# Attention scores from 64-partition products, a tile's two banks in the two halves of the TensorE array

**Profile.** How to read it: one execution, slowest core, us unless ns; L and a number is a source line. 1 busy time by engine, 2 the same in 40 slices (tenths; PEclk the granted TensorE clock), 3 DMA queues, 4 the chain that set the end, 5 groups by cost and what they waited for, 6 DMA issues and landing times.

```text
span 1100.0 us, 16727 instructions
## 1 busy us (share of the span) xinstructions
PE 1080.9 (98%) x5952; PEld 913.2 (83%) x5952; DVE 642.3 (58%) x1484; ACT 400.7 (36%) x734; POOL 337.0 (31%) x398
## 2 busy tenths in 40 slices
PE   6999999999999999999999999999999999999998
PEld 6777777777789999888888888899998888888886
DVE  6999998999674545545444677634334334334332
ACT  4778777877644322322322322211111111111111
POOL 5888887888964000000000375600000000000000
PEclk9999999999999999999999999999999999999999
DMA  6754565554260000000000023100001001001001
GB/s 142 173 128 107 126 152 116 116 113 101 69 211 1 1 1 1 1 1 1 1 1 1 20 95 96 59 1 1 29 1 29 1 1 39 1 1 36 4 1 38
DMA packets 103777, 55.35 MB, mean 50 GB/s; under 512 B 63888, under 2 KB 93584, under 8 KB 103696
## 3 DMA queue, kind: packets, MB, share of 16 engines
q1 hardware_dynamic: 102512, 53.99, 19.9%
q10 hardware_dynamic: 1184, 0.30, 0.1%
HBM read 30.93 MB, written 4.72 MB: 32 GB/s over the span
## 4 chain that ended last, share of the span: by engine, by line
PE 93%; DVE 3%; issue 1%; ACT 1%; DMA 1%; POOL 0%; SPq 0%; ACTq 0%; DVEq 0%; POOLq 0%
PE ps_h L1100 35%; PE ps_y L1126 35%; PE ps_scores L998 7%; PE ps_o L1079 7%; PE ps_pt L1012 5%; DVE neg_max L793 2%; PE ps_rem L931 2%; PE ps_rem L1017 1%; PE ps_scores L939 1%; DMA qk_raw<-in_k_dram 0%; DVE x_halves L882 0%; ACT turned L624 0%; DVE prob L809 0%; DVE act_out L836 0%; DVE x_halves L875 0%
## 5 line engine op out<-in xcount | busy, mean ns | idle before, releaser
L1100 PE MATMUL ps_h<-x_halves,w_late 128*128 128x512 f32 (+1 forms) x1440 | 316.0, 368 | 0.0
L1100 PEld LDWEIGHTS ps_h<-x_halves,w_late 128*128 128x128 f32 x1440 | 263.7, 188 | 36.2
L685 ACT ACTIVATE act_out<-ps_h 128x512 f32<-128x512 f32 (+1 forms) x80 | 44.4, 555 | 330.5 <-PE ps_h L1100 328.9
L1126 PE MATMUL ps_y<-g_hi,w_late 128*128 128x512 f32 (+1 forms) x480 | 146.3, 367 | 0.0
L1126 PE MATMUL ps_y<-w_late,g_hi 128*128 128x512 f32 x432 | 142.2, 390 | 0.0
L840 DVE TENSOR_TENSOR act_out<-ps_h,act_out 128x512 f32<-128x512 f32 (+1 forms) x80 | 51.0, 638 | 144.7 <-ACT act_out L685 144.7
L846 DVE CAST g_hi<-act_out 128x512 fp32r<-128x512 f32 (+1 forms) x160 | 75.9, 474 | 90.4 <-PE ps_y L1126 87.2
L678 ACT ACTIVATE act_out<-ps_h,neg_one 128x512 f32<-128x512 f32 (+1 forms) x80 | 51.7, 647 | 197.4 <-PE ps_h L1100 197.4
L849 DVE TENSOR_TENSOR g_lo<-act_out,g_hi 128x512 fp32r<-128x512 f32 (+1 forms) x160 | 119.4, 746 | 5.5
L635 ACT ACTIVATE expd<-ps_scores,neg_max 128x576 f32<-128x576 f32 x144 | 102.0, 741 | 53.2 <-DVE neg_max L793 53.2
L470 POOL TENSOR_SCALAR prob<-prob,row_inv 128x576 f32<-128x576 f32 x144 | 105.7, 745 | 40.7 <-DVE row_inv L825 36.7
(11 more groups left out here) (93 smaller groups left out, 1519.4 us busy)
## 6 DMA issues: line engine op xcount, KB each, us to landing
k_stack<-k_stack SPq DMA_DIRECT2D x60, 144.0 KB, 2.5
w_raw<-in_moe_w_in_dram SPq DMA_DIRECT2D x24, 256.0 KB, 2.9
w_raw<-in_moe_w_out_dram SPq DMA_DIRECT2D x24, 256.0 KB, 3.1
qk_raw<-in_k_dram SPq DMA_DIRECT2D x32, 144.0 KB, 3.0
out_dram<-xy SPq DMA_DIRECT2D x18, 256.0 KB, 3.0
qk_raw<-in_q_dram SPq DMA_DIRECT2D x30, 144.0 KB, 3.5
v_keys<-in_v_dram SPq DMA_DIRECT2D x32, 128.0 KB, 2.4
q_stack<-q_low SPq DMA_DIRECT2D x45, 64.0 KB, 2.0
```

The lines of the kernel that those rows point to most:

```text
L1100: last = nc.tensor.matmul(ps_h[:, c % 2, 0:width], w_in_block(w, c, kt), x_halves[:, x, kt, 0:width], start=kt == 0 and (w, x) == (0, 0), ...
L1126: last = nc.tensor.matmul(o, stays, moves, start=c == 0 and (w, g) == (0, 0), stop=c == NC - 1 and (w, g) == (1, 0))
```

**Starting point.**

| | before |
|---|---|
| time, median of 3 | 1101.18 us |
| time of the profiled execution | 1101.8 us |
| its span | 1100.0 us |
| TensorE busy | 1080.9 us (98%) |
| VectorE busy | 642.3 us (58%) |
| chain of waits: TensorE's share of the span | 93% |
| chain of waits: score products, line 998 / line 939 | 7% / 2% of the span |
| one full-height score product, 128 x 288 (median) | 294 ns |
| one half-height score product, 64 x 288 (median) | 438 ns |

**Computes.**

```python
scores = scale * np.matmul(q, k.transpose(0, 1, 3, 2))      # 4 batches x 8 heads, 576 x 64 each
thresh = np.max(scores, axis=-1, keepdims=True) - tau
scores = np.where(scores >= thresh, scores, -1000000000.0)
scores = scores - np.max(scores, axis=-1, keepdims=True)
attn = np.exp(scores)
attn = attn / (np.sum(attn, axis=-1, keepdims=True) + 1e-09)
x = np.matmul(attn, v)                                      # regrouped to 2304 x 512
# then twice: h = x @ w_in (512 x 2048), g = f(h), x = g @ w_out (2048 x 512)
```

**Patch.** Every score product is now made over 64 partitions, with one q part against one k part, four terms (high-high, high-low, low-high, low-low) for each bank. One bank's products lie on partitions 0 to 63 and the other's on 64 to 127, and they alternate instruction by instruction. Each q half has to lie on both partition halves ("near" where it was made, "far" where a DMA copies it), and k needs its other half copied only for the keys of one bank. GpSimd splits both heads of a pair in one operation over 128 partitions: one for high and two for low, of k and of q each, six in all instead of nine. The parts of even pairs are kept in `x_halves`, those of odd pairs in `halves_odd`; the copies of the first pair's k by GpSimd go away.

```diff
-    QW = S + REM
+    QW = S + 2 * REM
+    KW = HALF + REM
...
-    NSPLIT = 9
+    K_MOVES, Q_MOVES = 4 * 16, 8 * 16
+    NSPLIT = 6
     DIRECT_TILES = 4
+    SCORE_TERMS = ((0, 0), (0, 1), (1, 0), (1, 1))
...
-            q_high = sb(att, "q_high", [P, S], F32R)
-            q_low = sb(att, "q_low", [P, S], F32R)
-            q_stack = sb(att, "q_stack", [P, 2, 2, QW], F32R)
-            k_stack = sb(att, "k_stack", [P, 2, 2, 2, S], F32R)
+            halves_odd = sb(att, "halves_odd", [P, 4 * QW + 2 * S], F32R)
+            k_far = sb(att, "k_far", [P, 2, 2, KW], F32R)
...
+        def halves(p):
+            return halves_odd[:] if p % 2 else x_halves[:].rearrange("p a k c -> p (a k c)")
+        def q_near(p, half):
+            return halves(p)[:, half * QW:(half + 1) * QW]
+        def q_far(p, half):
+            return halves(p)[:, (2 + half) * QW:(3 + half) * QW]
+        def k_near(p, half):
+            return halves(p)[:, 4 * QW + half * S:4 * QW + (half + 1) * S]
+        FAR_KEYS = (slice(HALF, S), slice(0, KW))
+        LAST = slice(4 * P, S)
+        LAST_ONCE_MORE = slice(S + REM, QW)
...
+                which = part // 3
+                raw, near = turned[:, p % 2, which], (k_near, q_near)[which]
+                if part % 3 == 0:
+                    pool.wait_ge(prep_copied, 4 * (p - 1) + 2 * (which + 1))
+                    if part == 0 and p >= 2:
+                        pool.wait_ge(scores_ready, TPP * (p - 1))
+                    nc.gpsimd.tensor_scalar(near(p, 0)[:, 0:S], raw, 1.0, 1.0, ALU.mult,
                                             ALU.mult).then_inc(split_done, 1)
                 else:
...
+                    cols = PIECES[part % 3 - 1]
+                    pool.wait_ge(split_done, NSPLIT * (p - 1) + (K_HI_PART, Q_HI_PART)[which])
+                    nc.gpsimd.tensor_tensor(near(p, 1)[:, cols], raw[:, cols],
+                                            near(p, 0)[:, cols], ALU.subtract).then_inc(
+                                                split_done, 1)
...
+                    pool.wait_ge(scores_ready, NTILE - TPP)
...
-            for half in range(2):
-                pool.wait_ge((first_hi_done, first_lo_done)[half], 2)
-                for head in range(2):
-                    rows = native(head)
-                    nc.gpsimd.tensor_scalar(k_stack[rows, 0, head, half, :], first_k[half][rows, :],
-                                            1.0, 1.0, ALU.mult, ALU.mult).then_inc(native_done, 1)
...
-                for x in range(2):
-                    o = ps_scores[:, 2 * (t % 2) + x, 0:HALF]
-                    if i < 8:
-                        head = i % 2
-                        todo = [(head, i // 2, half, 0, x * HALF, HALF) for half in range(2)]
-                    else:
-                        todo = [(0, 4, half, 0, x * HALF, HALF) for half in range(2)]
-                        for half in range(2):
-                            if x == 0:
-                                todo += [(1, 4, half, 0, REM, HALF)]
-                            else:
-                                todo += [(1, 4, half, 0, REM + HALF, HALF - REM),
-                                         (1, 4, half, HALF - REM, 0, REM)]
-                    for m, (head, r, half, at, key, width) in enumerate(todo):
-                        last = nc.tensor.matmul(
-                            o[:, at:at + width], q_stack[:, par, head, r * P:(r + 1) * P],
-                            k_stack[:, par, head, half, key:key + width],
-                            start=m == 0, stop=m == len(todo) - 1)
+                low, high = (0, 0, HALF), (0, HALF, HALF)
+                if i < 8:
+                    todo = [(i % 2, i // 2 * P, ((low,), (high,)))]
+                else:
+                    todo = [(0, 4 * P, ((low,), (high,))),
+                            (1, S, (((0, REM, HALF),),
+                                    ((0, REM + HALF, HALF - REM), (HALF - REM, 0, REM))))]
+                for head, at, keys in todo:
+                    for term, (q_half, k_half) in enumerate(SCORE_TERMS):
+                        for x in range(2):
+                            rows, near = slice(D * x, D * x + D), x == head
+                            q = (q_near if near else q_far)(par, q_half)[rows, at:at + P]
+                            k = k_near(par, k_half) if near else k_far[:, par, k_half]
+                            for to, key, width in keys[x]:
+                                key -= 0 if near else FAR_KEYS[head].start
+                                last = nc.tensor.matmul(
+                                    ps_scores[:, 2 * (t % 2) + x, to:to + width], q,
+                                    k[rows, key:key + width],
+                                    start=term == 0 and (i < 8 or head == 0),
+                                    stop=(head, term, to + width) == (
+                                        todo[-1][0], len(SCORE_TERMS) - 1, HALF))
                 last.then_inc(scores_ready, 1)
```

More of the change, by code:

```diff
@@ L37, in fused_attention_mlps @@
     QK_LOADS, V_LOADS = 4 * 16, 4 * 16
-    K_MOVES, Q_HI_MOVES, Q_LO_MOVES = 4 * 16, 3 * 16, (2 * 16, 3 * 16)
-    FIRST_MOVES = 10 * 16
-    NSPLIT = 9
+    K_MOVES, Q_MOVES = 4 * 16, 8 * 16
+    NSPLIT = 6
     DIRECT_TILES = 4
+    SCORE_TERMS = ((0, 0), (0, 1), (1, 0), (1, 1))
     PREP_AT = P
@@ L145, in fused_attention_mlps @@
         k_moved = sem("k_moved")
-        q_hi_moved = sem("q_hi_moved")
-        q_lo_moved = [sem("q_lo_moved0"), sem("q_lo_moved1")]
+        q_moved = sem("q_moved")
         scores_ready = sem("scores_ready")
@@ L184, in fused_attention_mlps @@
         pool_passed = sem("pool_passed")
-        native_done = sem("native_done")
         first_moved = sem("first_moved")
@@ L263, in turn_tiles @@
             return [(TPP * p - p % 2 - 14 + 2 * y, 0) for y in range(4)]
-        K_PIECES = (slice(0, HALF), slice(HALF, S))
-        Q_PIECES = (slice(0, G1), slice(G1, S))
-        K_HI_PARTS, K_LO_PARTS, Q_HI_PARTS, Q_LO_PARTS = (1, 2), (4, 6), 7, (8, 9)
+        PIECES = (slice(0, HALF), slice(HALF, S))
+        K_HI_PART, K_LO_PART, Q_HI_PART, Q_LO_PART = 1, 3, 4, 6
         def split_tiles(p):
             if p == 1:
-                return (0, 0, 0, 0, 0, 0, 2, 2, 2)
-            return [TPP * p - p % 2 + d for d in (-10, -10, -10, -8, -8, -6, -6, -4, -4)]
+                return (0, 0, 0, 2, 2, 2)
+            return [TPP * p - p % 2 + d for d in (-10, -10, -8, -6, -6, -4)]
         TURNS = [(at, p, y) for p in range(1, NPAIR) for y, at in enumerate(turn_tiles(p))]
@@ L357, in load_v, with far_keys, far_queries @@
                                  v_pair[p, head, rem, :]).then_inc(v_loaded[par], 16)
+            def far_keys(p, half, moved):
+                for head in range(2):
+                    keys = FAR_KEYS[head]
+                    sp.dma_start(
+                        k_far[other(head), p % 2, half, 0:keys.stop - keys.start].bitcast(F32),
+                        k_near(p, half)[native(head), keys].bitcast(F32)).then_inc(moved, 16)
+            def far_queries(p, half, first, moved):
+                near, far = q_near(p, half), q_far(p, half)
+                sp.dma_start(far[other(0), first:S].bitcast(F32),
+                             near[native(0), first:S].bitcast(F32)).then_inc(moved, 16)
+                sp.dma_start(far[other(1), first:4 * P].bitcast(F32),
+                             near[native(1), first:4 * P].bitcast(F32)).then_inc(moved, 16)
+                for to, rows in ((far, other(1)), (near, native(1))):
+                    sp.dma_start(to[rows, LAST_ONCE_MORE].bitcast(F32),
+                                 near[native(1), LAST].bitcast(F32)).then_inc(moved, 16)
             def move_first():
@@ L362, in move_first @@
                     sp.wait_ge((first_hi_done, first_lo_done)[half], 2)
-                    for head in range(2):
[L364 to L367, removed]
-                    sp.wait_ge((first_hi_done, first_lo_done)[half], 4)
[L369 to L374, removed]
@@ L376, in move_k @@
-            def move_k(p):
[L377 to L382, removed]
-            def move_q(p):
[L385 to L398, removed]
@@ new lines, in move_first @@
+                    far_keys(0, half, first_moved)
+                for half in range(2):
+                    sp.wait_ge((first_hi_done, first_lo_done)[half], 4)
+                    far_queries(0, half, DIRECT_TILES // 2 * P, first_moved)
+            def move_k(p):
+                for half, part in ((0, K_HI_PART), (1, K_LO_PART)):
+                    sp.wait_ge(split_done, NSPLIT * (p - 1) + part)
+                    far_keys(p, half, k_moved)
+            def move_q(p):
+                for half, part in ((0, Q_HI_PART), (1, Q_LO_PART)):
+                    sp.wait_ge(split_done, NSPLIT * (p - 1) + part)
+                    far_queries(p, half, 0, q_moved)
@@ L565, in step @@
                 t0 = 2 * j - LEAD
```

(69 more changed lines are left out.)

**Forecast.** The prediction took TensorE to bound the attention stage: 1101 us, plus 51 us for half-height pairs in the scores, less about 5 us for idle time filled and the start, gives 1147 us, range 1118 to 1160.

**Outcome.** Run time went up by 1.2%.

The kernel became slower: 1114.91 us median (1114.57 to 1115.33) against 1101.63 us in the runs beside it. The ratio is 1.0123, 95% interval 1.0109 to 1.0137, that is 13.3 us.

The account below looks back on a forecast made before the run.

Parts of the forecast that it names:

- What bounds the kernel: Attention stage, roughly the first 290 us: TensorE bounds it, so score time goes almost whole into the end; GpSimd savings nothing.
- The price of a pair of half-height products: Scores: 624 side-by-side pairs cost about 0.25 us each, not 0.16; 156 us against 105, plus 51 us.
- The strongest way to faster: Scores: pairs stream in 0.12 us in steady state, taking 75 us; VectorE caps the gain, giving 1081 us; chance 0.12.

**Why the prediction was wrong.**

The prediction said 1147 us (1118 to 1160), 46 us slower; measured were 1114.91 us, 13.3 us slower. The size was wrong because of its price for a pair. That the kernel became slower at all has another cause, which the prediction did not name; on the side it was right by luck.

**What bounds the kernel: right.** TensorE was said to bound the attention stage, so that time given in the scores would go whole into the end and time saved on GpSimd would be worth nothing. After the change TensorE is busy for 49.84 of 50 us there. With the new splits and copies kept, but full-height products put back, the kernel took 1100.83 us, as before the change.

**The price of a pair of half-height products, 0.25 us: wrong, and this step broke the sum.** It was read from the first two tiles, 16 products in 2.29 us, and explained by their weight loads. In the middle of the kernel after, pairs start every 0.13 us, as single full-height products do before, and two tiles take 1.26 us to the next group against 1.25 us with full-height products (medians of 54 steps). The 0.25 us came from a stretch in which TensorE ran at half its rate. When it was given 20 transposes beforehand, the same 16 products, with the same 16 weight loads, took 1.46 us, so it was not the loads that set the price. The 438 ns that one half-height product lasts in the table of the kernel before come from that stretch too; in the kernel after the median is 292 ns. The trace before had held the warning: eight 128 x 128 transposes took 1.91 us at 20.58 us and 1.04 us in the next step (23.93 us), and eight full-height score products took 2.26 us at 18.05 us against 1.28 us later.

```profile
18.05 2.26 PE L998 MATMUL ps_scores<-k_stack,q_stack 128*128 128x288 f32 x8 [2.00 <-DVE prob L809]
20.58 1.91 PE L1012 MATMUL ps_pt<-ident,prob 128*128 128x128 f32 x8
23.93 1.04 PE L1012 MATMUL ps_pt<-ident,prob 128*128 128x128 f32 x8
```

The granted clock column did not give it: it reads 1.00 for 15 to 20 us of the kernel before. In the run with full-height products in the new layout it reads 0.50 for the same stretch, where the same eight products also last 2.26 us:

```profile
15.00:20.00 5.00, 3.00 (x13) 2.69 (x12) 4.27 (x13) 1.48 (x2) 4.61 (x7) 1.00 0.97 228
```

```profile
15.00:20.00 5.00, 2.85 (x11) 2.19 (x10) 3.98 (x14) 1.76 (x3) 4.92 (x8) 0.50 0.75 169
```

The first row is of the kernel before, the second of that run; the granted clock is the third number from the end. Such a column can be blind at the start of a trace; the duration of a known shape is not.

**The strongest way to faster: half right.** It said that the early pairs were slow because their low halves were still being made, and that a pair then streams in 0.12 us; 0.13 was measured. The reason that it gave fell: with 20 transposes ahead of them, and the low halves made as before, the early pairs were fast. From this it took scores of 75 us against 105. But the 0.16 us for one full-height product held the same slow start and the idle ends of each step: in the middle of the kernel, eight full-height products take 1.28 us, less the 0.29 us that one lasts and over seven starts 0.14 us each, the longer first gap included. With both at this pace there was no gain to be had.

**The main cause, which the prediction lacked: the change of array height.** Each step now goes from full-height transposes to half-height scores, and TensorE then neither loads weights nor starts a product for 0.20 us (median) after the last transpose began; before it was 0.03 us. Summed over the 69 steps that follow a transpose this is 10.7 us of the 13.3. On the way back out nothing is added: to the first product with v it is 0.22 us in both kernels. Two runs show this cost by itself. One more product per step, 64 columns wide, brought the old kernel to 1106.47 us when it spanned 128 partitions and to 1127.39 us when it spanned 64: 20.9 us for two changes of height in each of 70 steps, 0.15 us each. The Trainium skill, page "TensorEngine Tiling (Array Packing)", section "Key Properties", says that changing the tiling mode, not just the tile, drains the TensorE; the traces agree in that the next load and product wait, with the 0.20 us above. The same section says that different tiles can load weights and multiply in parallel, and the traces agree here too: the two products of a pair start 5 ns apart at the median.

**The rest.** The 16 steps with a last tile take 3.0 us more, 0.19 us each, from their first score product to the next group. That the narrow products do it (eight instead of four) is read from the traces; no run changes them alone. The ordinary steps give back 0.2 us, so all from the first score product on is 2.8 us. 10.7 and 2.8 us are 13.5 us, and the profiled span grew by 13.1 us. Against the kernel with full-height products in the same layout the half-height ones took 14.1 us more (1114.91 less 1100.83).

**What to carry to other kernels.**

Two half-height products of 288 columns side by side were worth as much as one full-height product here, not more: where 128 partitions can be filled by stacking, as here, splitting them gives nothing back. A block of half-height products among full-height ones pays at its edges, here 0.15 to 0.17 us for a change, so few long blocks should be better than many short ones; here a step's scores last only 1.3 us. And before a price is taken from the first microseconds of a trace, the duration of the same shape, or of any shape that recurs, is to be compared with its duration in the middle.

**What the runs showed of the hardware.**

- A weight load of the same height starts while the product before it still runs (0.13 us into a transpose that lasts 0.27 us). Between full-height transposes or scores and half-height products, load and product do not start until 0.20 to 0.22 us after the product before began, in both directions.
- The way from half-height scores to the products with v (128 partitions, 64 columns of weights) takes as long as the way there from full-height scores: 0.22 us at the median after a score product of 288 columns, and 0.13 us after one of 64 columns, in both kernels. Why the change of height adds nothing there stays open.
- After 4.1 us of transposes, the next transposes and half-height products ran at the faster rate (six 96 x 96 transposes in 0.66 us against 1.20 us without). The granted clock fell again, to 0.72 on average between 10 and 15 us, when TensorE was busy for 2.9 of 5 us, and to 0.50 between 15 and 20 us.
- 6 to 7 us less work for GpSimd in each 50 us, and 3.7 MB less moved by DMA (51.67 against 55.35 MB), left the time as it was when full-height products were kept (ratio 0.9998, 0.9989 to 1.0008), with TensorE busy for 49.84 of 50 us.
